# Attention rounds: reciprocal ahead of bias and maximum on VectorE, values ahead of scores on TensorE

### What does this kernel compute?

```python
B, H, S, D = 2, 8, 768, 64              # n_global = 8, n_local = 96
scores = np.matmul(q, k.transpose(0, 1, 3, 2)) / np.sqrt(D)
keep = is_global | is_local             # first 8 keys, or the last 96 positions
scores = np.where(keep, scores + bias, -1e9)
scores = scores - np.max(scores, axis=-1, keepdims=True)
a = np.exp(scores)
a = a / (np.sum(a, axis=-1, keepdims=True) + 1e-09)
attn_out = np.matmul(a, v)
# then _moe_ref(attn_out), then _moe2_ref(...)
```

### What does the change do?

On VectorE the reciprocal of tile w+1 is issued ahead of bias and maximum of tile w+2. On TensorE, for rounds 1 to 44, the values of tile w-1 are issued ahead of the scores of tile w+3; the last three rounds keep their order.

```diff
                     turn(w)
+                    if w >= 1 and w < UB - 3:
+                        values(w - 1)
                     if w + 3 < UB:
                         score(w + 3)
 ...
-                    if w >= 1:
+                    if w >= UB - 3:
                         values(w - 1)
 ...
                 inverse(0)
                 for w in range(UB):
                     m, i = w // QT, w % QT
+                    if w + 1 < UB:
+                        inverse(w + 1)
                     if w + 2 < UB:
                         bias_max(w + 2)
-                    if w + 1 < UB:
-                        inverse(w + 1)
                     if w >= 1 and w - 1 not in COPY_ACT:
                         copy_turned(w - 1)
```

### Where does the old version spend its time?

The page is one execution under the profiler, slowest core; times in us unless marked ns, Lnnn a source line. Parts: engine busy times, 40 slices in busy tenths (PEclk is TensorE's granted clock), DMA queues, the critical chain, the costliest instruction groups (busy, mean ns, idle before and its releaser), DMA issues.

```text
span 782.0 us, 11550 instructions
## 1 busy us (share of the span) xinstructions
PE 758.8 (97%) x4218; PEld 613.9 (79%) x4218; DVE 375.7 (48%) x851; ACT 324.1 (41%) x637; POOL 205.7 (26%) x267
## 2 busy tenths in 40 slices
PE   7999999999999999999999999999999999999994
PEld 5666557887878887788888887798898989898883
DVE  5777866542625235343245662545253455454331
ACT  5788864333242223341135541444242444443321
POOL 5478830000000400003200234332243422242421
PEclk9999999999999999999999999999999999999998
DMA  8768405400010000100333365446164374655221
GB/s 187 209 170 273 116 3 164 152 10 1 1 54 1 2 0 1 54 1 0 108 106 126 93 178 106 121 116 180 23 188 107 99 196 125 162 158 140 46 51 23
DMA packets 76380, 75.30 MB, mean 96 GB/s; under 512 B 46302, under 2 KB 53982, under 8 KB 76320
## 3 DMA queue, kind: packets, MB, share of 16 engines
q1 hardware_dynamic: 68272, 61.64, 26.6%
q0 software_dynamic: 7760, 12.89, 8.8%
q10 hardware_dynamic: 288, 0.00, 0.0%
HBM read 62.32 MB, written 13.75 MB: 97 GB/s over the span
## 4 chain that ended last, share of the span: by engine, by line
PE 87%; DVE 5%; DMA 2%; SPq 2%; issue 1%; ACT 1%; POOL 1%; DVEq 0%; ACTq 0%
PE banks L513 26%; PE banks L544 13%; PE banks L1047 11%; PE banks L1068 10%; PE banks L1110 8%; PE banks L1076 4%; PE banks L1089 4%; PE banks L1722 2%; PE banks L1702 2%; PE banks L1687 1%; SPq L1530 1%; PE banks L1037 1%; DMA rawv<-in_v_dram 1%; DMA rawk<-in_k_dram 1%; PE banks L1668 1%
## 5 line engine op out<-in xcount | busy, mean ns | idle before, releaser
L513 PE MATMUL banks<-XN,W_mid 128*128 128x512 f32 x552 | 134.5, 396 | 0.0
L513 PEld LDWEIGHTS banks<-XN,W_mid 128*128 128x128 f32 x552 | 103.5, 188 | 25.5 <-issue 1.0
L406 POOL DMA_INDIRECT slots<-entry,slot_x x24 | 23.9, 996 | 268.3 <-DVE slot_x L835 261.9
L1068 PE MATMUL banks<-W_mid,XN 128*128 128x512 f32 x240 | 72.2, 399 | 0.0
L513 PE MATMUL banks<-XN,W 128*128 128x512 f32 x288 | 70.5, 397 | 0.0
L513 PEld LDWEIGHTS banks<-XN,W 128*128 128x128 f32 x288 | 53.4, 188 | 14.4 <-issue 2.0
L650 ACT ACTIVATE HT<-act_b 128x512 fp32r<-128x512 f32 x36 | 22.8, 634 | 94.4 <-DVE act_b L756 86.3
L1110 PE MATMUL banks<-W_mid,XN 128*128 128x512 f32 x180 | 56.5, 406 | 0.0
L1606 POOL TENSOR_TENSOR prob<-prob,rinv 128x512 f32<-128x512 f32 (+1 forms) x47 | 47.5, 1010 | 32.5 <-DVE rinv L1909 32.3
L754 DVE TENSOR_TENSOR act_b<-act_b,banks 128x512 f32<-128x512 f32 x36 | 24.7, 686 | 64.5 <-ACT act_b L643 61.4
L934 POOL DMA_INDIRECT out_dram<-xT x16 | 25.5, 1596 | 102.0 <-DVE xT L1249 83.1
(11 more groups left out here) (228 smaller groups left out, 1417.6 us busy)
## 6 DMA issues: line engine op xcount, KB each, us to landing
stage<-in_moe_w_dram SPq DMA_DIRECT2D x64, 512.0 KB, 3.9
rawv<-in_v_dram SPq DMA_DIRECT2D x16, 192.0 KB, 3.3
out_dram<-zrow SPq DMA_DIRECT2D x1, 3072.0 KB, 12.8
moe_rows<-xT SPq DMA_DIRECT2D x12, 256.0 KB, 2.5
rawq<-in_q_dram SPq DMA_DIRECT2D x14, 192.0 KB, 3.2
rawk<-in_k_dram SPq DMA_DIRECT2D x14, 192.0 KB, 3.8
stage<-in_moe_w_gate_dram SPq DMA_DIRECT2D x4, 512.0 KB, 3.6
stage<-in_moe_w_val_dram SPq DMA_DIRECT2D x4, 512.0 KB, 3.8
```

Of the source, the lines that this page charges most:

```text
L513: last = nc.tensor.matmul(bank[2 * kind + n % 2][:], up_weight(kind, hw, k, c), xn[:, hx, k, :], start=(m == 0 and k == 0), stop=(m == 2 a ...
L1068: last = nc.tensor.matmul(bank[5 + t][:], he_pair[:, k, hh, t * P:(t + 1) * P], w2_part(e, hw, k), start=(q == 1), stop=(q == 24))
```

### How long did it take before?

| | |
|---|---|
| time, median of 3 (lowest to highest) | 784.19 us (783.99 to 786.34) |
| time of the profiled execution | 783.9 us |
| its span | 782.0 us |
| TensorE busy over the span | 758.8 us (97%) |
| VectorE, ScalarE, GpSimd busy | 375.7, 324.1, 205.7 us |
| TensorE busy in 30 to 60, 60 to 90, 90 to 120 us | 27.67, 27.36, 28.20 us of 30 |
| granted TensorE clock in 15 to 120 us | 1.00 |
| one exponential (L1785), mean | 469 ns |

### What did the forecast say?

In attention, TensorE was taken as near its limit, just ahead of VectorE, with the change closing a single-round loop through both. The loop's 21 us, less about 2 and up to 6.0, left 13 us: 797 us, slower, range 786 to 807 us.

### What happened to the run time?

New time over old: 1.0233, so slower.

The changed kernel takes 803.20 us (median, 802.07 to 804.9) against 784.09 us for the kernel before in the same comparison (782.81 to 786.34). The ratio is 1.0233, with a 95% interval of 1.0208 to 1.0258: slower, by 19.1 us.

What follows compares the result with a forecast made beforehand.

Steps and rivals of the forecast that it cites:

- The loop: In attention, scores, bias and maximum, turned tile's copy, values, next scores: 2.85 us, 0.87 above the mean round, 21 us over 24 copies.
- The deductions: In attention, about 2 us for shorter first tiles and up to 6.0 us of turnings' waiting, off 21 us, leaving 13 us.
- the shorter first tiles: In the attention rounds, the first tiles are shorter, which takes about 2 us off the 21 us.
- turnings that wait for GpSimd's normalizing: In attention, turnings wait 6.0 us for GpSimd's normalized tile; an earlier reciprocal can shorten this, up to 6.0 us off.
- The coupling to the exponentials: Bias and maximum wait for the previous round's exponentials, tying VectorE to ScalarE in rounds where ScalarE copies; counted as nothing.
- strongest case for the other side: In attention, copies early enough in most rounds, earlier reciprocal removing 6.0 us of waiting: 778 us; faster had chance 0.09.

### Why was the prediction right, and where its terms were off?

The forecast was slower, 797 us within 786 to 807 us; measured were 803.20 us against 784.09 us.

**Main cause.** Values ahead of scores put VectorE's copies on a loop of a single round: scores of tile w+2, bias and maximum on them, the copies behind these in VectorE's order, the values that wait for the copies, the next scores. That order alone, with VectorE's order left as before, cost 27.7 us (813.50 us against 785.83 us). With that order on TensorE kept, and the two copies alone moved ahead of bias and maximum on VectorE, the kernel took 789.76 us, and the control with scores first and the same VectorE order 789.17 us. So it is the copy's place behind bias and maximum that makes values first dear; the later scores as such cost nothing that these runs show.

**The loop was right, in length and in number.** The prediction summed 2.85 us for the round from durations of the kernel before; one round of the changed kernel, with no copy of finished values in it, took 2.81 us from scores to scores. The 0.04 us between them lie in the step from the copy's end to the values: put at 0.09 us, it took 0.05 us here. The prediction charged the 24 rounds in which VectorE copies the turned tile with 0.87 us each, 21 us in all. Measured from scores to scores, these 24 rounds grew from 46.6 to 67.8 us, by 21.2 us. That the mean, 2.83 us, comes so near is in part luck: it holds a round of 2.33 us, with a shorter first tile, rounds of 3.14 us, in which VectorE copies finished values too, and a last one of 3.62 us, in which VectorE works 0.90 us for the dense layer.

**The deductions were mis-sized.** The prediction took 8 us off the 21 us and came to 13 us; measured were 19.1 us by the medians and 18.8 us in rounds 1 to 44. About 2 us were for the shorter first tiles: most of these lie within the 24 rounds, which grew by 21.2 us all the same. Up to 6.0 us were for turnings that wait for GpSimd's normalizing, which an earlier reciprocal shortens. It does: this wait is 11.1 us with values first alone and 3.4 us with both changes, but the kernel before had only 7.2 us of it, so 3.8 us went. In the 20 rounds with ScalarE's copy the net gain was 2.45 us: 15 of them became 4.7 us shorter, and 5 became 2.3 us longer. In these 5 VectorE copies finished values out of the PSUM bank that the next even tile's values overwrite, and that copy stands behind bias and maximum too; the prediction did not charge it.

**What the reciprocal's move gave.** Values first alone cost 27.7 us, both changes together 19.1 us, so the move gives back 8.6 us. In the profiled executions 5.2 us of it lie in the 24 rounds (73.0 us with values first alone, 67.8 us with both): the reciprocal, in front, no longer lengthens the loop, for which the prediction had 0.28 us a round, 6.7 us in all.

**The coupling to the exponentials, counted as nothing, costs little but not nothing.** The reciprocal ahead of bias and maximum alone made the kernel 2.3 us slower (788.10 us against 785.83 us). Its wait becomes dear when a copy is set between the reciprocal and bias and maximum: then exponentials, reciprocal, copy, bias and maximum form a loop of their own, 2.52 us in one round, and the kernel took 797.19 us, against 789.76 us with the reciprocal moved behind them.

**The way to a faster kernel did not come.** The prediction's strongest case for the other side was that the copies are early enough in most rounds, for 778 us. They were not: 23 of the 24 rounds became longer by 0.48 us or more, and in a round read from the trace the copy started 0.74 us after bias and maximum did, and TensorE stood 0.61 us for it.

### What carries over to other kernels?

Before two steps are swapped on one engine, write down for each engine the order of one round, and look for a chain of waits that leaves a step and comes back to the same step of a later round. If it comes back one round later, no round is shorter than the chain; if two rounds later, two rounds share it. Here the swap changed no step's work and made a chain that had two rounds' time come back after one; the partner that closed the loop was a copy on another engine, which lay ready but stood behind a step that waited. An order that costs 27.7 us with one partner's order costs 0.6 us with another, so two engines' orders are to be tried together, not one by one. And to see what such a loop cost, add up the lengths of the rounds that have it: the waits that the profile put down to this copy grew by 11.1 us on TensorE's products, the rounds by 21.2 us.

### What did the runs show of the hardware?

Near the end of attention TensorE fell to half clock in the profiled execution of the changed kernel. The windows view (window, its length, busy us of TensorE's products, weight loads, VectorE, ScalarE and GpSimd, granted clock, DMA share, GB/s):

```profile
120.00:122.00 2.00, 1.66 (x12) 0.92 (x12) 1.97 (x10) 1.02 (x4) 1.10 (x2) 1.00 0.00 0
122.00:124.00 2.00, 0.93 (x9) 0.60 (x10) 1.35 (x7) 1.82 (x5) 1.14 (x2) 0.81 0.00 0
124.00:126.00 2.00, 2.00 (x10) 1.21 (x8) 0.73 (x5) 0.78 (x3) 0.73 (x1) 0.50 0.00 0
...
130.00:132.00 2.00, 2.00 (x17) 1.48 (x16) 0.27 (x1) 1.08 (x3) 0.00 (x0) 0.98 0.00 0
```

The clock went from 1.00 to 0.50, the lower of the two levels (1.2 GHz), after a stretch of 2 us in which TensorE was busy for 0.93 us, and was back at 0.98 in the stretch from 130 us, behind stretches of work (2.00 us of 2 in that from 124 us). The chain of waits shows what this cost in that execution:

```profile
122.47 0.56 DVE pT L1918
123.07 0.99 PE banks L1722 x8
124.06 1.18 PE banks L1687 x4
...
126.47 1.12 PE banks L1722 x8
127.60 1.05 PE banks L1702 x4
128.64 1.64 PE banks L513 x4
130.28 0.59 PE banks L1722 x8
130.87 0.59 PE banks L1702 x4
131.46 0.93 PE banks L513 x4
```

Against 0.66 us for values that wait and for scores, 0.59 us for turnings and 0.93 us for the dense products at full clock, the five long pieces are 0.33 + 0.52 + 0.46 + 0.46 + 0.71 = 2.5 us longer, an estimate. The fall comes behind a wait of the values for VectorE's copy of 1.41 us, and was not tested by itself. It isn't peculiar to this change: with the reciprocal moved alone, TensorE stood at 0.50 from 14 to 18 us in the profiled execution.
